# A chained mLSTM, gated-MLP and expert-attention kernel: attention scores from three f32r products instead of one f32 product, and another order of loads and work in the front

### Which function is being tuned?

```python
# 1. gated linear recurrence over 768 tokens, 8 heads of 40
m_new = maximum(f_gate[:, :, t] + m, i_gate[:, :, t])
f_stab, i_stab = exp(f_gate[:, :, t] + m - m_new), exp(i_gate[:, :, t] - m_new)
C = f_stab * C + i_stab * outer(v_t, k_t);  n = f_stab * n + i_stab * k_t
y[:, :, t] = sigmoid(o_gate[:, :, t]) * (C @ q_t) / maximum(abs(n . q_t), 1)
# 2. x = y as (batch, 768, 320)
h = relu(x @ w_in);  u, v = halves of h (512 each)
v_n = (v - mean(v)) / sqrt(var(v) + 1e-6)
v_s = einsum('ts,bsd->btd', w_spatial, v_n) + b_spatial
x = (u * v_s) @ w_out
# 3. four experts with heads of 64, two of them chosen for a token
logits = x @ w_gate;  w = softmax over the two largest logits
for e in range(4):
    q, k, v = x @ wq[e], x @ wk[e], x @ wv[e]
    a = softmax(causal(q @ k.T / 8))
    out += w[chosen e] * (a @ v @ wo[e])
```

### Which lines change?

- Scores: q and k are evicted into an f32r part (ScalarE, now for k too) and an f32r rest (VectorE, the bank less the f32r part). Each score part is then three f32r products that accumulate, high by high, rest by high, high by rest, with the rest of k in two tiles of 384 keys. The rests take the place of other tiles of the same batch (VK, GQ, the output buffer) and two new ones. The causal mask stays a VectorE addition, as before.
- Recurrence: both halves of the value product lie in one pair of banks, and VectorE adds them in two operations instead of four.
- Gates: their logits are evicted apart from the values, in an operation of their own on ScalarE, before the values.
- Front: 48 bf16 products with nobody reading them, ahead of the first transposes; the composites' factors are loaded right after the first piece of weights, without the 64 rows that were loaded twice; chunk 1 is loaded beside chunk 0; weight pieces 3 and 4 wait for the decay rows; GpSimd waits with its copy for the last of the three parts of the gates; and the lists of order are others.

```diff
@@ order of the front (RAMP) and of a batch (BATCH)
-RAMP = """kw0 c0.0.0 c0.0.1 c0.0.2 c0.1.0 c0.1.1 D0 c0.1.2 c1.0.0 S0 w3 cl0.0 c1.0.1 cl0.1 D1 O0 kw1 c1.0.2 c1.1.0 kw2 c1.1.1 S1
-w4 c1.1.2 c2.0.0 cl1.0 D2 O1 kw3 c2.0.1 c2.0.2 S2 c2.1.0 w5 c2.1.1 cl1.1 c2.1.2 D3 O2 cl2.0 c3.0.0 cl2.1 S3 c3.0.1 w6
...
+RAMP = """c0.0.0 c0.0.1 kw0 c0.0.2 c0.1.0 c0.1.1 c0.1.2 D0 cl0.0 S0 c1.0.0 c1.0.1 kw1 w3 O0 D1 c1.0.2 S1 cl0.1 c1.1.0 c1.1.1 w4
+cl1.0 kw2 c1.1.2 O1 D2 cl1.1 c2.0.0 S2 w5 c2.0.1 c2.0.2 kw3 D3 O2 c2.1.0 c2.1.1 cl2.0 S3 c2.1.2 kw4 c3.0.0 w6 c3.0.1
...
-BATCH = """v3 kw0+ kw1+ u1 v4 v5 u2 u3 D0+ vend u4 u5 sig+ S0+ sp0.0 sp0.1 O0+ D1+ sp1.0 sp1.1 gated0 S1+ sp2.0 sp2.1 D2+ O1+
...
-score0 score1 vc4 vc5 q0.1 gates xt4+ q1.0 xt5+ score2 score3 k1.1 q1.1 evict0.0 evict1.0 turn0.0 score4 evict2.0 pv0
-keep0 turn1.0 turn2.0 evict2.1 score5 turn2.1 turn3.0 pv1 evict3.0 evict3.1 keep1 score6 turn3.1 turn4.0 evict4.0
-evict4.1 evict5.0 pv2 keep2 turn4.1 evict3.2 turn3.2 score7 evict5.1 evict6.0 score8 turn5.0 turn5.1 evict5.2 pv3
...
+BATCH = """kw0+ v3 u1 v4 v5 D0+ u2 u3 vend u4 S0+ u5 sig+ sp0.0 kw1+ sp0.1 sp1.0 O0+ D1+ sp1.1 kw2+ sp2.0 gated0 sp2.1 gated1
...
+vc4 xt3+ vc5 gates q0.1 k0.1 k1.0 xt4+ evict0.0 q1.0 turn0.0 xt5+ score2 pv0 score3 keep0 q1.1 k1.1 evict1.0 score4
+evict3.0 turn1.0 turn2.0 evict2.0 score5 turn3.0 pv1 evict2.1 evict3.1 keep1 turn2.1 score6 turn3.1 evict3.2 turn3.2
+pv2 evict4.0 evict5.0 keep2 score7 evict6.0 turn4.0 turn4.1 evict4.1 pv3 keep3 turn5.0 turn5.1 evict5.1 score8 turn6.0
...
@@ -163,6 +163,7 @@
 KV, KG = 2, 12
+WARM = 48
@@ -199,9 +200,11 @@
         GQ = sb("GQ", [P, 2 * ND * HF], f32r)
-        qS = late[:, 0:2 * S].rearrange("p (e n) -> p e n", e=2)
-        kS = late[:, 2 * S:4 * S].rearrange("p (e n) -> p e n", e=2)
-        vg = late[:, 2 * NC * DU - NC * (EV + E):2 * NC * DU].rearrange("p (t n) -> p t n", t=NC)
+        VKf = VK[:, :, :].rearrange("p a n -> p (a n)")
+        qS, kS = [VKf[:, j * 2 * S:(j + 1) * 2 * S].rearrange("p (e n) -> p e n", e=2) for j in range(2)]
+        rest0 = VKf[:, 4 * S:6 * S].rearrange("p (j n) -> p j n", j=2)
+        rest = sb("rest", [P, HF], f32r)
+        vg = late[:, 6 * S:6 * S + NC * EV].rearrange("p (t n) -> p t n", t=NC)
         low = late[:, 2 * NC * DU:]
@@ -240,6 +243,8 @@
         ones = RU[P - BH:P, 0:3 * S // 2].bitcast(bf16).rearrange("p (a n) -> p a n", a=3)
+        with nc.sbuf_tensor("rest_q", [P, HF], f32r) as rest_q:
+            pass
         outb = sb("outb", [P, 2, DM])
@@ -265,7 +270,7 @@
         lx, wins = sb("lx", [P, NC, E]), sb("wins", [P, NC, E])
-        lg = vg[:, :, EV:EV + E]
+        lg = sb("lg", [P, NC, E])
         lm, ls = sb("lm", [P, NC]), sb("ls", [P, NC])
@@ -282,7 +287,7 @@
         psST = psI[:, :, HC:2 * HC].rearrange("p u (h n) -> p u h n", h=HH)
-        psPV = [x.rearrange("p (h n) -> p h n", h=HH) for x in (obank[:, 0:HC], psI[:, 1, 2 * HC:3 * HC])]
+        psPV = psI[:, :, 2 * HC:3 * HC].rearrange("p k (h n) -> p k h n", h=HH)
@@ -398,6 +404,14 @@
+        def rest_of(j, p, hf):
+
+            if p == 0:
+                return rest0[:, j, hf * HF:hf * HF + HF]
+            if hf:
+                return GQ[:, (6 + j) * HF:(7 + j) * HF]
+            return rest[:, :] if j else rest_q[:, :]
+
         def xrow(kt):
@@ -431,6 +445,7 @@
             chunk(0)
+            chunk(1)
             sp.wait_ge(ones_set, 1)
@@ -440,7 +455,6 @@
             decays(0)
-            chunk(1)
             decays(1)
@@ -494,7 +508,7 @@
             pool.wait_ge(gstack, 1)
-            pool.wait_ge(gsum, 2)
+            pool.wait_ge(gparts, 3)
             pool.tensor_copy(t1[0:BH, :], AB[BH:2 * BH, :]).then_inc(gcopy, 1)
@@ -601,13 +615,20 @@
+            def factor(dst, name):
+
+                src = A[name].rearrange("p (k n) -> p k n", k=KT)
+                act.dma_start(dst[:, 0:2, :], src[:, 0:2, :]).then_inc(c_ld, 16)
+                act.dma_start(dst[0:HD, 2, :], src[0:HD, 2, :]).then_inc(c_ld, 16)
+
             act.wait_ge(gate_ld, 32)
+            piece(0)
+            factor(wcat, "wcat")
+            factor(wout_t, "wout_t")
+            act.dma_start(Y[:, :, :], A["oN"][0, :, :].rearrange("(c p) n -> p c n", p=P)).then_inc(o_ld, 16)
+            for n in range(1, NST):
+                piece(n)
             act.wait_ge(consts, 11)
-            for n in range(NST):
-                piece(n)
-            act.dma_start(Y[:, :, :], A["oN"][0, :, :].rearrange("(c p) n -> p c n", p=P)).then_inc(o_ld, 16)
-            act.dma_start(wcat, A["wcat"].rearrange("p (k n) -> p k n", k=KT)).then_inc(c_ld, 16)
-            act.dma_start(wout_t, A["wout_t"].rearrange("p (k n) -> p k n", k=KT)).then_inc(c_ld, 16)
             act.activation(neg[:, :], ident[:, :], ACT.Copy, scale=-1.0).then_inc(neg_set, 1)
@@ -630,6 +651,7 @@
             act.activation(ebc[:, :, :], psE[:, 0:GB].rearrange("p (c n) -> p c n", c=NS), ACT.Exp).then_inc(cols, 1)
+            act.wait_ge(rows_ld[0], 32)
             for n in range(NST, NST + 2):
@@ -669,12 +691,14 @@
                     act.wait_ge(ring_full, ring_at("vc", b, t))
-                    act.activation(vg[:, t, :], ring_bank("vc", b, t)[:, 0:EV + E], ACT.Copy).then_inc(vc_ready, 1)
-                if name == "q":
+                    act.activation(lg[:, t, :], ring_bank("vc", b, t)[:, EV:EV + E], ACT.Copy).then_inc(lg_ready, 1)
+                    act.activation(vg[:, t, :], ring_bank("vc", b, t)[:, 0:EV], ACT.Copy).then_inc(vc_ready, 1)
+                if name in ("q", "k"):
                     hf, p = at
-                    act.wait_ge(ring_full, ring_at("q", b, hf, p))
-                    act.activation(qS[:, p, hf * HF:hf * HF + HF], ring_bank("q", b, hf, p)[:, 0:HF], ACT.Copy,
-                                   scale=QSCALE).then_inc(q_ready, 1)
+                    act.wait_ge(ring_full, ring_at(name, b, hf, p))
+                    dst = (qS if name == "q" else kS)[:, p, hf * HF:hf * HF + HF]
+                    act.activation(dst, ring_bank(name, b, hf, p)[:, 0:HF], ACT.Copy,
+                                   scale=QSCALE if name == "q" else 1.0).then_inc(q_hi if name == "q" else k_hi, 1)
                 if name == "gates":
@@ -747,10 +771,9 @@
                 for u in range(2):
-                    for g in range(2):
-                        part = Tr[CS * u:CS * u + CS, HH * g:HH * g + HH, :]
-                        V.tensor_tensor(part, part, psPV[u ^ g][CS * u:CS * u + CS], ALU.add).then_inc(o_read, 1)
-                dve.wait_ge(o_read, 4 * m + 4)
+                    part = Tr[CS * u:CS * u + CS].rearrange("p (g h) n -> p g h n", g=2)
+                    V.tensor_tensor(part, part, psPV[CS * u:CS * u + CS, ::1 - 2 * u], ALU.add).then_inc(o_read, 1)
+                dve.wait_ge(o_read, 2 * m + 2)
                 yc = Chain(dve, ychain, KAY * (NC * b + c), KAY)
@@ -785,7 +808,7 @@
                 ch = Chain(dve, lchain, KG * b, KG)
-                dve.wait_ge(vc_ready, NC * b + NC)
+                dve.wait_ge(lg_ready, NC * b + NC)
                 dve.wait_ge(exp_table, 1)
@@ -861,10 +884,19 @@
                         V.tensor_tensor(ur[:, x % 6, :], ur[:, x % 6, :], bk, ALU.mult).then_inc(g_ready, 1)
+                    if name == "q":
+                        hf, p = at
+                        dve.wait_ge(q_hi, QN[b, hf, p])
+                        if (hf, p) == (0, 1):
+                            for r in range(2):
+                                wait(dve, out_st[r], 16 * b * NC // 2)
+                        V.scalar_tensor_tensor(rest_of(0, p, hf), ring_bank("q", b, hf, p)[:, 0:HF], QSCALE,
+                                               qS[:, p, hf * HF:hf * HF + HF].bitcast(f32), ALU.mult, ALU.subtract).then_inc(q_ready, 1)
                     if name == "k":
                         hf, p = at
-                        dve.wait_ge(ring_full, ring_at("k", b, hf, p))
-                        V.tensor_copy(kS[:, p, hf * HF:hf * HF + HF], ring_bank("k", b, hf, p)[:, 0:HF]).then_inc(k_ready, 1)
+                        dve.wait_ge(k_hi, QN[b, hf, p])
+                        V.tensor_tensor(rest_of(1, p, hf), ring_bank("k", b, hf, p)[:, 0:HF],
+                                        kS[:, p, hf * HF:hf * HF + HF].bitcast(f32), ALU.subtract).then_inc(k_ready, 1)
                     if name == "gates":
@@ -998,7 +1030,7 @@
                 pe.wait_ge(kw_ready, m + 1)
-                wait(pe, o_read, 4 * m)
+                wait(pe, o_read, 2 * m)
                 for h in range(HH):
@@ -1010,13 +1042,11 @@
                 pe.wait_ge(p_ready, m + 1)
-                if m == 0:
-                    pe.wait_ge(c_lo, 1)
-                wait(pe, o_read, 4 * m)
+                wait(pe, o_read, 2 * m)
                 pe.wait_ge(mst_ready, (NC + 1) * b + c + 2)
                 for h, u, g in tiles4():
                     keys, n = half(u ^ g), HH * g + h
```

(68 more changed lines are left out.)

### What does the profiler show before the change?

One profiled execution on the slowest core, in us unless ns is written; L12 is line 12 of the kernel. 1 busy time (PEld: TensorE's weight loads), 2 busy tenths in 40 slices (PEclk: granted clock), 3 DMA queues, 4 the chain that ended last, 5 costly groups with the idle time before them and its releaser, 6 DMA issues.

```text
span 586.8 us, 16146 instructions
## 1 busy us (share of the span) xinstructions
PE 559.9 (95%) x6746; PEld 471.6 (80%) x6746; DVE 359.3 (61%) x914; ACT 232.2 (40%) x517; POOL 227.2 (39%) x340
## 2 busy tenths in 40 slices
PE   0799899999999999999999999999999999999997
PEld 0356689999967789999977789999977789999675
DVE  7469778576577356676577356576577353225771
ACT  2634337112456345212365345212366342113562
POOL 6113513433378222324278222234278311212781
PEclk9999989999999999999999999999999999999999
DMA  8646523132200012232110012130000010000001
GB/s 267 215 116 175 145 77 80 51 89 75 56 33 2 35 35 51 60 83 60 43 61 2 23 46 51 50 92 3 2 1 1 24 45 1 1 2 1 1 1 68
DMA packets 39303, 32.63 MB, mean 56 GB/s; under 512 B 28800, under 2 KB 35584, under 8 KB 39104
## 3 DMA queue, kind: packets, MB, share of 16 engines
q1 hardware_dynamic: 36720, 24.71, 15.5%
q10 hardware_dynamic: 2512, 6.89, 3.4%
HBM read 27.07 MB, written 4.52 MB: 54 GB/s over the span
## 4 chain that ended last, share of the span: by engine, by line
PE 84%; DVE 4%; issue 4%; ACT 3%; DMA 2%; POOL 2%; SPq 1%; POOLq 0%; DVEq 0%
PE tb L947 37%; PE sA L947 25%; PE ob L947 8%; PE sB L947 6%; PE tb L1130 6%; ACT RU L695 1%; DVE nmax L880 1%; PE tb L1046 1%; DMA KVN<-in_kvN 1%; POOL Y L520 1%; DMA rows_scratch<-RU 1%; POOL AR L515 0%; ACT stage L685 0%; PE sA L1046 0%; DVE AR L906 0%
## 5 line engine op out<-in xcount | busy, mean ns | idle before, releaser
L947 PE MATMUL tb<-w_hi,VK 128*128 128x384 f32 x216 | 59.1, 342 | 0.5 <-DVE VK L777 0.5
L947 PE MATMUL sA<-w_hi,VK 128*128 128x384 f32 x168 | 47.3, 344 | 0.0
L535 POOL TENSOR_TENSOR rstd<-ve,mhalf 128x1 f32<-128x1 f32 x24 | 13.8, 574 | 83.1 <-DVE ve L840 83.0
L947 PEld LDWEIGHTS tb<-w_hi,VK 128*128 128x128 f32 x216 | 39.5, 188 | 1.2 <-ACT RU L664 0.7
L542 POOL TENSOR_TENSOR GQ<-RU,GQ 128x384 fp32r<-128x384 f32 x16 | 16.1, 1016 | 58.9 <-ACT GQ L668 58.9
L509 POOL TENSOR_TENSOR KVN<-KVN,ecol 128x320 f32<-128x320 f32 x24 | 18.7, 783 | 51.4 <-DMA KVN<-in_kvN 44.9
L831 DVE BATCH_NORM_STATS2 bst<-pt 128x6 f32<-128x512 f32 x24 | 16.6, 692 | 32.7 <-ACT pt L642 32.7
L947 PE MATMUL tb<-w_lo,VK 128*128 128x384 f32 x108 | 36.4, 337 | 0.0
L553 POOL TENSOR_TENSOR rr<-rr,mone 128x2 f32<-128x2 f32 x48 | 34.1, 711 | 4.0
L551 POOL TENSOR_SCALAR rr<-rs 128x2 f32<-128x2 f32 x48 | 10.7, 223 | 64.3 <-DVE wins L818 44.9
L515 POOL TENSOR_TENSOR AR<-AR,rden 128x320 f32<-128x320 f32 x24 | 18.9, 786 | 37.7 <-DVE rden L759 37.7
(11 more groups left out here) (229 smaller groups left out, 1610.2 us busy)
## 6 DMA issues: line engine op xcount, KB each, us to landing
qkT<-in_qkT SPq DMA_DIRECT2D x48, 160.0 KB
KVN<-in_kvN SPq DMA_DIRECT2D x24, 320.0 KB, 4.4
stage<-in_weights ACTq DMA_DIRECT2D x10, 384.0 KB, 4.8
out<-outb SPq DMA_DIRECT2D x24, 160.0 KB, 1.8
Y<-in_oN SPq DMA_DIRECT2D x3, 960.0 KB, 5.1
late<-in_wcat ACTq DMA_DIRECT2D x1, 1158.0 KB, 12.4
Y<-in_oN ACTq DMA_DIRECT2D x1, 960.0 KB, 10.2
OT<-in_wout_t ACTq DMA_DIRECT2D x1, 768.0 KB, 13.7
```

Of the source, the lines that this page charges most:

```text
L535: pool.tensor_tensor(rstd[:, t:t + 1], ve[:, t:t + 1], mhalf[:, :], ALU.pow).then_inc(rstd_ready, 1)
L947: return nc.tensor.matmul(out, lhsT, rhs, start=start, stop=stop, **kw)
```

### What were the times without the change?

| | before |
|---|---|
| median of 3 runs | 589.79 us (584.79 to 591.42) |
| profiled execution, its own time | 588.64 us |
| its span in the profile | 586.8 us |
| PE busy (matmul) | 559.9 us, 95% |
| VectorE busy | 359.3 us, 61% |
| ScalarE busy | 232.2 us, 40% |
| GpSimd busy | 227.2 us, 39% |
| chain that ended last | PE 84%, VectorE 4%, issue 4%, ScalarE 3%, DMA 2%, GpSimd 2% |

### What happened to the run time?

Run time went up by 0.56%.

Run side by side, the kernel before took 585.57 us (median of 20 runs) and the changed one 589.70 us (20 runs): ratio 1.0056, 95% interval 1.0033 to 1.0079. The change makes the kernel slower by a little over half a per cent, by the ratio 3.3 us (the medians lie 4.1 us apart). The profiled execution has a span of 590.1 us against 586.8. The runs of the kernel before fall into two groups, near 584 and near 590 us, and the profiled execution of the changed kernel, at 591.99 us, is the slowest of its 20 runs, so a single profile places the end of the front to some 2.5 us only, and medians and repeats decide.

A forecast was written before the change was run, and what follows sets the result against it. The PE was taken to bound the kernel (busy 95% of the span, 84% of the chain of waits). From 589.8 us, 5 for the front and 3 for the scores were subtracted, giving 581.8; predicted 582 us, range 572 to 595.

The forecast's parts named there:

- the front's term: Front: a gain of 5 us, made of 4 of 6.5 us from PE speed and 1 of a 2.7 us wait.
- The composites (products of w_out with the experts' weights) were to begin at about 20 us again: Front: factors land before 19.6 us, but transposes wait for GpSimd's copy and addition (1.4 and 1.5 us), so the start hardly moves.
- The unread products were to bring the PE to its later speed: Front, 19.6 to 33.2 us: 48 unread products speed up a PE at half its later speed; 6.5 us, 4 counted.
- the 1 us counted of the PE's 2.7 us wait for GpSimd: Front: of the PE's 2.7 us wait, 1 us was counted as gained.
- VectorE and the weights: Front: these then bound part of it, so only 4 us of the 6.5 us were counted.
- Scores were to give 0.8 us a batch: Twelve score steps of each batch: f32r products instead of about 10.8 us; 0.8 us a batch counted, 3 us in all.
- The rival, that the two experts' products don't run beside each other,: Scores: 15 us a batch instead of 10.8, about 601 us in all; no own chance, slower by over 1% 0.15.

### Why was the prediction wrong?

The forecast was 582 us, 1.3% faster than the 589.8 us known then: 5 us less from the front and 3 us less from the scores. Measured was 589.7 us, 0.56% slower (0.33 to 0.79%) than the kernel before run beside it (585.6 us in 20 runs, so the base of the sum was high by 4 us as well). The step that failed is the front's term: it was counted as a gain of 5 us, and the front lost about 5. The early load of chunk 1, which made the loss, has no place in the sum: it was put at nothing without a reason.

**The main cause.** Chunk 1 of the recurrence (640 KB, half of it in pieces of 80 floats, 320 bytes) is now loaded beside chunk 0, into the time in which the DMA engines are already full with weights and factors. With its load alone put back, the changed kernel took 584.8 us, ratio 0.9955 (0.9919 to 0.9992) instead of 1.0056 (1.0033 to 1.0079). The time passes on like this, in the profile of the changed kernel against that of the kernel with this load put back: between 9 and 18 us the DMA moved 2.13 MB instead of 3.06, at full share; weight pieces 1 and 2, which the new order puts last, were ready at 23.2 and 24.7 us instead of 19.2 and 20.3; ScalarE, which takes its work in order, made the decay exponentials 4.4 us later; the PE waited 4.3 us for it instead of 1.7, and worked at half clock (granted clock 0.50) for some 6 us behind that wait instead of 3; the front ended 6.6 us later (91.45 against 84.87 us). By the medians of the runs (589.7 and 584.8 us) the difference is 4.9 us.

**The composites (products of w_out with the experts' weights) were to begin at about 20 us again, held by GpSimd and not by the load of their factors.** Right: 20.13 us, behind transposes that waited for GpSimd until 18.47.

**The unread products were to bring the PE to its later speed, worth 6.5 us, of which 4 were counted.** This part of the front's term failed, and so did most of the 1 us counted of the PE's 2.7 us wait for GpSimd at the end of the recurrence, which is 2.3 us still. The products end, the PE then waits 2.43 us for GpSimd, and the composites run at a granted clock of 0.51: 5.36 us for the first three, 5.78 before. Without the products the kernel took 589.3 us, the same, and the three composites 4.87 us. With GpSimd's old wait the transposes follow the products at once and the same three composites took 3.04 us at a granted clock of 1.00, so the gap is what spoiled the products; but the kernel still took 590.2 us, since the PE then waited 4.6 us for the decay rows and 2.6 us for ScalarE. The speed of these composites wasn't what bounded the front: the loads and ScalarE's list were.

**The prediction saw the factors come earlier and didn't ask what came later for it.** It named "VectorE and the weights" as a bound of the front, and priced it as a smaller gain, not as a loss. The new order of loads by itself is no loss: alone on the old front it gave 582.8 us, ratio 0.9945 against 0.9965 without it, because pieces 1 and 2 were then ready at 18.7 us. It is the early chunk that makes its last members late. With the order of loads alone put back, the changed kernel took 586.5 us, ratio 1.0012: the wait for ScalarE was gone, and the PE waited 2.8 us for the factors instead. With the early chunk alone on the old front, the PE waited 5.0 us for the factors, and the kernel took 586.1 us. So the early chunk delays something under either order; with the old one its cost is smaller and not clear of the noise (ratio 0.9995 with it, 0.9965 without, with intervals that overlap), with the rest of the changed front it is 1.0% (1.0056 with it, 0.9955 without).

**Scores were to give 0.8 us a batch, 3 us in all.** Right in kind and nearly in size: by starts in the trace they take 10.24 us a batch instead of 10.87, 0.63 us, 2.5 us in all. Half of it is given back inside the batch, whose period shrinks by only 0.34 us; the projections to values and logits ("vc") take 9.34 us instead of 9.08 in the new order of steps. With the whole front of before and all else of the change the kernel took 583.7 us, ratio 0.9965 (0.9925 to 1.0004): some 2 us, which the front's loss of about 5 us covers. The profiles say the same: behind the front the kernel before takes 500.5 us, the changed kernel 498.6. The scores weren't run alone, so that they are what gives these 2 us is read from the traces.

**The rival, that the two experts' products don't run beside each other,** is refuted: a pair of products of 512 columns takes 0.23 us from start to next start, what one product of 512 columns alone would take at 0.46 ns a column (single products of 260 columns start every 0.12 us).

**Left open.** Why the DMA moves less at the same share isn't shown. The early chunk brings small packets (852 under 512 B against 266 in the same 9 us), but with the early chunk and ScalarE's loads in the old order there were 1129 of them between 9 and 18 us, and the DMA moved 3.04 MB, 338 GB/s. So the low rate comes with the early chunk and the new order together, and no run says how; a chunk in larger pieces wasn't tried. The Trainium skill, in "DMA: Bandwidth & Descriptors" (section Specifications), asks for at least 512 B for line rate; no run here singles that out, and the 338 GB/s speak against it as the cause. The Trainium skill also says in "DMA: Bandwidth & Descriptors" (section Issuing engines are not separate DMA queues) that loads of different engines share and interleave on the same 16 DMA engines. The trace agrees: a load that SyncE issued held up those that ScalarE had issued, whose pieces 1 and 2 were ready at 23.2 and 24.7 us instead of 19.2 and 20.3.

### What carries over to other kernels?

A load moved earlier isn't free when the DMA engines are already full: ask which load now lands last, and which in-order engine has a wait for that one ahead of work that others need. Compare what the DMA engines move in that stretch with and without the moved load, not only its bytes: here 640 KB more in flight went with 0.9 MB less moved in 9 us. And the products that were only to bring the PE to speed were worth nothing here, because the PE then waited for another engine, and because loads set the pace. Last, a forecast of a change in several parts needs a term for each part, also for those that look free.

### What did the runs show of the hardware that was not expected?

- Narrow f32r products don't run at the rate of wide ones: a pair of 128-column products (two halves of the rows) starts every 0.11 us, a pair of 512 columns every 0.23 us, so the narrow one takes half the time for a quarter of the columns. That is only part of why f32r saved 0.63 us a batch, and not the 3.4 us that 0.46 ns a column would have given (10.8 less 7.4). By that rate a step of 128, 256, 512 and 640 columns would hold the PE for 0.18, 0.35, 0.71 and 0.88 us; it was 0.48, 0.50, 0.90 and 1.24, so a step costs 0.15 to 0.36 us more at each of these widths.
- Behind the 48 unread products and a 2.43 us wait the granted clock was 0.51 from 18 to 25 us (0.50 is the 1.2 GHz level); where the transposes followed the products at once it was 1.00 in that stretch, and three 512-wide composites took 3.04 us instead of 5.36. The recorded clock alone doesn't tell the speed: without the products it is 1.00 in the same stretch, as in the kernel before, and the three took 4.87 and 5.78 us.
- When the front's matmuls get fast differs between executions of the same front: with the front of before a 512-wide composite took 2.07 us at 29.1 us in the one profile and 1.12 us at 27.6 us in the other (the kernel with the scores and batches as changed).
- At nearly the same DMA share the rate differed widely with which loads were in flight and in which order. Between 9 and 18 us it was 340 GB/s with the new order of loads alone, 338 with the early chunk and the old order, and 237 with both (251 to 276 in three other kernels with both).
